# First stage of an attention and two gated layers: loads spread over the levels, idle matmuls ahead of the first, own products behind the last keys

**Profile.** One profiled execution on the slowest core, in us unless ns is written; L12 is line 12 of the kernel. 1 busy time (PEld: TensorE's weight loads), 2 busy tenths in 40 slices (PEclk: granted clock), 3 DMA queues, 4 the chain that ended last, 5 costly groups with the idle time before them and its releaser, 6 DMA issues. The chain is left out here.

```text
span 1052.1 us, 25998 instructions
## 1 busy us (share of the span) xinstructions
PE 1026.8 (98%) x11322; PEld 889.2 (85%) x11322; DVE 524.7 (50%) x684; ACT 331.1 (31%) x557; POOL 249.3 (24%) x179
## 2 busy tenths in 40 slices
PE   6889999999999999999999999999999999999998
PEld 6778888888888888888888887888898988989888
DVE  5668845863675377538733222843506235062350
ACT  2333223132313221332233233633405235052340
POOL 3635521560255035405520121410000000000000
PEclk9989999999999999999999999999999999999999
DMA  9340041015012300320000401211010010100000
GB/s 344 152 182 3 33 147 66 2 37 177 32 33 76 107 32 33 111 72 32 32 2 31 151 1 60 77 60 45 8 34 19 15 45 5 30 25 15 15 1 29
DMA packets 21984, 62.35 MB, mean 59 GB/s; under 512 B 2816, under 2 KB 6272, under 8 KB 21888
## 3 DMA queue, kind: packets, MB, share of 16 engines
q1 hardware_dynamic: 21312, 59.72, 16.3%
q10 hardware_dynamic: 576, 1.20, 0.3%
HBM read 51.46 MB, written 9.44 MB: 58 GB/s over the span
## 5 line engine op out<-in xcount | busy, mean ns | idle before, releaser
L1298 DVE SCALAR_TENSOR_TENSOR sqr<-relu,sb_col 128x512 f32<-128x512 f32 x96 | 80.5, 840 | 207.6 <-ACT relu L1249 206.1
L1016 POOL TENSOR_TENSOR R<-R,arena 128x512 f32<-128x512 f32 x72 | 119.8, 1679 | 209.7 <-PE level_ps L378 200.8
L897 DVE TENSOR_TENSOR u_raw<-value_ps,u_raw 128x512 f32<-128x512 f32 x72 | 49.8, 691 | 156.1 <-PE value_ps L506 156.1
L698 ACT ACTIVATE u_raw<-gate_ps 128x512 f32<-128x512 f32 x72 | 43.1, 598 | 200.5 <-PE gate_ps L506 200.5
L1217 PE MATMUL o_ps<-wt_hi,g_lo 128*128 128x384 f32 x288 | 96.2, 334 | 0.0
L1217 PE MATMUL o_ps<-wt_hi,g_hi 128*128 128x384 f32 x288 | 96.2, 334 | 0.0
L1217 PE MATMUL o_ps<-wt_lo,g_hi 128*128 128x384 f32 x288 | 96.2, 334 | 0.0
L704 ACT ACTIVATE u_hi<-u_raw 128x512 fp32r<-128x512 f32 x72 | 45.5, 631 | 145.2 <-DVE u_raw L897 145.2
L518 PE MATMUL o_ps<-u_hi,wo_hi 128*128 128x512 f32 x216 | 88.7, 411 | 0.3
L506 PE MATMUL value_ps<-x_hi,w_hi 128*128 128x512 f32 x216 | 85.6, 396 | 0.0
L800 DVE TENSOR_TENSOR K<-K,arena 128x512 f32<-128x512 f32 x72 | 68.1, 957 | 34.2 <-PE level_ps L378 27.6
(11 more groups left out here) (159 smaller groups left out, 2135.8 us busy)
## 6 DMA issues: line engine op xcount, KB each, us to landing
kr_nat<-kr SPq DMA_DIRECT2D x11, 768.0 KB, 4.4
K<-kT SPq DMA_DIRECT2D x12, 512.0 KB, 5.1
arena<-wT SPq DMA_DIRECT2D x12, 512.0 KB, 4.4
R<-rT SPq DMA_DIRECT2D x10, 512.0 KB, 3.6
v_sb<-v SPq DMA_DIRECT2D x12, 384.0 KB, 5.0
w_raw<-wgv SPq DMA_DIRECT2D x12, 384.0 KB, 15.5
x_scratch<-x_sb SPq DMA_DIRECT2D x18, 256.0 KB, 2.3
x_raw<-x_scratch SPq DMA_DIRECT2D x6, 768.0 KB, 4.5
```

Source lines behind the costliest of these rows:

```text
L698: act.activation(u[:, f % 2], gate_ps[:], ACT.Silu).then_inc(silu_done, 1)
L897: dve.tensor_tensor(u[:, f % 2], value_ps[:], u[:, f % 2], ALU.mult).then_inc(u_done, 1)
L1016: pool.tensor_tensor(q, q, decay(blk, l, 0), ALU.mult).then_inc(rmul_done, 1)
L1298: dve.scalar_tensor_tensor(out=sq[f % 2][:], in0=relu[f % 2][:], scalar=sb_col[:, 0:1], in1=relu[f % 2][:], op0=ALU.mult, op1=ALU.mult).th ...
```

**Starting point.**

- median of 3 runs: 1054.85 us (1053.62 to 1057.44)
- the profiled execution: 1053.84 us, its span 1052.1 us
- TensorE busy: 1026.8 us, 98% of the span
- VectorE, ScalarE, GpSimd busy: 524.7, 331.1, 249.3 us
- first pairs of keys and queries: at 7.46 us
- key products of the last level but one end: at about 46 us
- second reading of the state ends: at about 69.5 us
- first matmul of the gated layer: at 77.71 us
- moved by DMA in the first 85 us: 17.85 MB

**Reference program.**

```python
# r, k, v, w: (4, 8, 768, 48); u: (8, 48)
state = np.zeros((B, H, D, D))
for t in range(S):
    cur = einsum('bhd,bhe->bhde', u[None] * kt, vt)
    y[:, :, t] = einsum('bhd,bhde->bhe', rt, state + cur)
    state = wt[:, :, :, None] * state + einsum('bhd,bhe->bhde', kt, vt)

x = y.transpose(0, 2, 1, 3).reshape(3072, 384)
xn = x / sqrt(mean(x * x, -1) + 1e-6) * rms_g
g = xn @ w_gate                                 # 384 x 1536
x = (g / (1 + exp(-g)) * (xn @ w_val)) @ w_out  # 1536 x 384

h = maximum(x @ w_in, 0)                        # 384 x 2048
out = (s * (h * h) + b) @ w_out2                # 2048 x 384
```

**Change tried.** It alters stage 0 only, and the order of loads around it.

- The sync queue loads three of the twelve weight pieces at once; the natural-layout tiles wait for level 1, the values and two pieces for level 2, three pieces for levels 3 and 4, two pieces of the output weights for level 5. Everything of stage 1, and the weights left, waits for the second reading of the state (`y_done` 2), with keys and queries first.
- TensorE begins with 11 idle matmuls on a cleared tile; within the levels one idle matmul follows a block instead of two, and none the very first; around the turns of x there are 9 and 3 instead of 12 and 5.
- VectorE no longer converts the masks (they come as bytes), clears `near` in two parts, does the last key products of both blocks ahead of the last decays, puts the own products (`first_own_products`) behind these, and the first `lower_weights` behind the states.
- ScalarE splits two pieces of the output weights after the keys have left PSUM, not before `place_near`.

```diff
-    ZEROED, POOL_ZEROED = 1, 1
+    ZEROED, POOL_ZEROED = 2, 1
+    zeros = near_flat[:, 0:P]
@@ sync
-        load_keys(0, 0)
-        load_decay(0, 0)
-        load_keys(0, 1)
-        load_decay(0, 1)
+        for blk in range(2):
+            load_keys(0, blk)
+            load_decay(0, blk)
         sp.dma_start(u_b[:], a["u"].partition_broadcast(P)).then_inc(const_in, 16)
         sp.dma_start(g_col[:], a["g"]).then_inc(const_in, 16)
-        load_natural(0)
-        load_natural(1)
-        load_values(0, 0)
-        load_values(0, 1)
-        for f in range(F1):
-            sp.dma_start(w_raw[:, f] ..., a["wgv"][f]).then_inc(weights_in[f], 16)
-        for j in range(WO_PIECES):
-            sp.dma_start(wo_raw[:, 2 * j:2 * j + 2] ..., a["wo"][...]).then_inc(wo_in[j], 16)
-        for s in range(NSB):
+        for f in range(3):
+            load_weights(f)
+        for blk in range(2):
+            sp.wait_ge(level_done, level_no(0, 1, blk))
+            load_natural(blk)
+        for blk in range(2):
+            sp.wait_ge(level_done, level_no(0, 2, blk))
+            load_values(0, blk)
+            load_weights(3 + blk)
+        for f in range(5, 8):
+            sp.wait_ge(level_done, level_no(0, 3, 1) + f - 5)
+            load_weights(f)
+        for j in range(2):
+            sp.wait_ge(level_done, level_no(0, 5, j))
+            load_out_weights(j)
+        sp.wait_ge(y_done, 2)
+        for blk in range(2):
+            load_keys(1, blk)
+            load_queries(1, blk)
+        for blk in range(2):
+            load_decay(1, blk)
+        load_weights(8)
+        load_out_weights(2)
+        load_natural(2)
+        load_values(1, 0)
+        load_values(1, 1)
+        for f in range(9, F1):
+            load_weights(f)
+            load_out_weights(f - 6)
+        for s in range(1, NSB):
             if s >= 2:
                 store(s - 2)
-            if s > 0:
-                load_natural(2 * s + 1)
+            load_natural(2 * s + 1)
@@ tensor
-        def keep_busy(n, ps):
+        def keep_busy(n, ps, tile=eye[:]):
             for _ in range(n):
-                pe.matmul(ps[:, 0:P], eye[:], eye[:], start=True, stop=True, skip_group_check=True)
+                pe.matmul(ps[:, 0:P], tile, tile, start=True, stop=True, skip_group_check=True)
         def first_attention():
-            pe.wait_ge(eye_in, 16)
+            pe.wait_ge(zeroed, 1)
+            keep_busy(11, value_ps, zeros)
             for l in range(LV - 1):
                 for blk in range(2):
                     level(0, l, blk)
-                    keep_busy(2, value_ps)
+                    if l == 0 and blk == 1:
+                        pe.wait_ge(eye_in, 16)
+                    if l > 0 or blk == 1:
+                        keep_busy(1, value_ps)
...
             turn_x(0, range(0, C))
-            keep_busy(12, gate_ps)
+            keep_busy(9, gate_ps)
             turn_x(0, range(C, CH))
-            keep_busy(5, gate_ps)
+            keep_busy(3, gate_ps)
@@ scalar, first_attention
             for f in range(8):
                 upper_weights(f)
-            for j in range(2):
-                upper_out_weights(j)
             place_near(0)
             place_far(0, [0])
             for n in range(CH):
                 keys_out(0, n)
             place_far(0, [1])
+            for j in range(2):
+                upper_out_weights(j)
@@ vector, place
-                dve.wait_ge(masks_done, 1)
+                dve.wait_ge(masks_in, 16)
+                dve.wait_ge(zeroed, ZEROED)
@@ vector, first_attention
                     multiply_keys(0, l, blk)
-                    if l == 0 and blk == 0:
-                        dve.wait_ge(masks_in, 16)
-                        dve.tensor_copy(masks ..., masks_f[:]).then_inc(masks_done, 1)
-                        dve.wait_ge(zeroed, ZEROED)
...
-            first_own_products()
             for blk in range(2):
                 multiply_keys(0, LV - 1, blk)
+            for blk in range(2):
                 double_decay(0, LV - 1, blk)
+            first_own_products()
             sum_alpha(0)
-            lower_weights(0)
             for n in range(CH):
                 advance_state(0, n)
+            lower_weights(0)
...
-        dve.memset(near[:], 0.0).then_inc(zeroed, 1)
+        dve.memset(zeros, 0.0).then_inc(zeroed, 1)
+        dve.memset(near_flat[:, P:], 0.0).then_inc(zeroed, 1)
```

More of the change, by code:

```diff
@@ L165, in attention_and_gated_phase @@
         eye = sb("eye", [P, P])
-        masks_f = sb("masks_f", [P, NEAR * HALF])
         masks = sb("masks", [P, NEAR, HALF], U8)
@@ L186, in attention_and_gated_phase @@
     tiles_ps = level_ps[:].rearrange("p (n t) -> p n t", t=HALF)
+    near_flat = near[:].rearrange("p j b t -> p (j b t)")
+    zeros = near_flat[:, 0:P]
     near_tiles = near[:].rearrange("p j b t -> p (j b) t")
@@ L227, in attention_and_gated_phase @@
     x1_in = sem("x1_first_in")
-    zeroed, masks_done, pool_zeroed, eps_done = sem("zeroed"), sem("masks_done"), sem("pool_zeroed"), sem("eps_done")
+    zeroed, pool_zeroed, eps_done = sem("zeroed"), sem("pool_zeroed"), sem("eps_done")
     level_done, kt_done, half_done, y_done, upd_done, xt_done = (
@@ L322, in store, with load_weights, load_out_weights @@
                 sp.dma_start(x1_dram[g][:, j], x1_sb[j][:]).then_inc(x1_out[j], 16)
-        load_keys(0, 0)
-        load_decay(0, 0)
-        load_keys(0, 1)
-        load_decay(0, 1)
+        def load_weights(f):
+            sp.dma_start(w_raw[:, f].rearrange("p j k m -> p (j k m)"), a["wgv"][f]).then_inc(weights_in[f], 16)
+        def load_out_weights(j):
+            sp.dma_start(wo_raw[:, 2 * j:2 * j + 2].rearrange("p f d -> p (f d)"),
+                         a["wo"][:, j * PIECE:(j + 1) * PIECE]).then_inc(wo_in[j], 16)
@@ L328, in _ @@
+        for blk in range(2):
+            load_keys(0, blk)
+            load_decay(0, blk)
         sp.dma_start(u_b[:], a["u"].partition_broadcast(P)).then_inc(const_in, 16)
         sp.dma_start(g_col[:], a["g"]).then_inc(const_in, 16)
-        load_natural(0)
-        load_natural(1)
-        load_values(0, 0)
-        load_values(0, 1)
-        for f in range(F1):
-            sp.dma_start(w_raw[:, f].rearrange("p j k m -> p (j k m)"), a["wgv"][f]).then_inc(weights_in[f], 16)
-        for j in range(WO_PIECES):
-            sp.dma_start(wo_raw[:, 2 * j:2 * j + 2].rearrange("p f d -> p (f d)"),
-                         a["wo"][:, j * PIECE:(j + 1) * PIECE]).then_inc(wo_in[j], 16)
@@ L761, in _ @@
         act.dma_start(eye[:], a["c_eye"]).then_inc(eye_in, 16)
-        act.dma_start(masks_f[:], a["c_masks"]).then_inc(masks_in, 16)
+        act.dma_start(masks[:], a["c_masks"]).then_inc(masks_in, 16)
         act.dma_start(R[1][:], a["rT"][1]).then_inc(r_in[1], 16)
@@ L968, in first_attention @@
                     multiply_keys(0, l, blk)
-                    if l == 0 and blk == 0:
-                        dve.wait_ge(masks_in, 16)
-                        dve.tensor_copy(masks[:].rearrange("p l f -> p (l f)"), masks_f[:]).then_inc(masks_done, 1)
-                        dve.wait_ge(zeroed, ZEROED)
                     if l < NEAR:
@@ L1358, in constants @@
         masks[:, l] = (s % SUB // (2 * m) == t // (2 * m)) & (s % (2 * m) < m)
-    return {"c_masks": masks.reshape(P, -1), "c_eye": np.eye(P, dtype=np.float32)}
+    return {"c_masks": masks.astype(np.uint8), "c_eye": np.eye(P, dtype=np.float32)}
 def by_channel(t):
```

**Estimate beforehand.** The prediction took the first stage's chain of small steps as the path, with TensorE pacing its levels, then VectorE if the clock holds. Terms 11 + 1 + 3.9 + 2 - 2 made 16 us: 1039 us, range 1032 to 1048.

**After the run.** Change in run time: -0.61%.

The changed kernel takes 1049.08 us (median of 6 runs, 1046.46 to 1050.33) against 1054.90 us before (6 runs, 1053.62 to 1057.44): the ratio is 0.9939, 95% interval 0.9923 to 0.9955. It is faster by 0.6%, about 6 us, where 16 were forecast.

A forecast was written before the change was run, and what follows sets the result against it.

The forecast's parts named there:

- That the first stage is the path, and TensorE nearly gapless behind it: Small steps until the first gated matmul at 77.71 us, TensorE nearly gapless after; first-stage savings are saved at the end.
- The levels, 11 us: First-stage attention levels: one idle matmul less per block, and a raised clock that holds, were to win 11 us.
- the bound of 15.7 us: Most the levels could win if VectorE sets the pace: 38.76 us stretch, 24.61 busy, less a 1.5 us mask cast.
- Own products, 1 us: Between levels and first reading, on VectorE: only the 0.95 us weight split moved behind the states counts, 1 us won.
- The stall of 3.9 us in the second reading: TensorE's wait for "issue" in the second state reading should go, as next tiles load after it: 3.9 us won.
- The tail, 2 us: Before the gated layer: twelve slow idle matmuls hold back the second turn, inputs ready at about 73.1; 2 us back.
- New stalls, 2 us: Next-stage keys and decays land just as their level wants them; 2 us of new stalls allowed as a loss.

**Why the forecast of 16 us was wrong, step by step.**

The main cause of the measured gain is this: TensorE gets through the attention levels of the first stage sooner, at its slow clock (granted 0.50, 1.2 GHz, from 11 to 38 us, with TensorE busy for 26.02 of 27). Two parts of the change do it. One idle matmul less per block takes blocks from 3.01 to 2.59 us; with the second one put back, the gated layer starts 3.2 us later and the kernel takes 1054.32 us against 1049.08. And the loads spread over the levels keep TensorE from waiting for "issue"; with the loads of the kernel before, 5.4 us of such waits come in place of 0.5, the gated layer starts 5.9 us later and the kernel takes 1052.59 us. The idle matmuls in front of level one bring nothing: without them it takes 1044.56 us. By the ratios to the kernel before, each taken beside its own run, these differences are 5.7, 3.0 and 3.9 us. They do not add up to the gain, as the parts act on each other and the second layer differs by up to 3.3 us between these kernels.

- **That the first stage is the path, and TensorE nearly gapless behind it**: right as far as the stage goes. The first gated matmul came 7.47 us sooner and the second layer 7.3 us sooner. Of that 1.6 us were lost in the second layer, where the clock fell to 0.52 from 687.0 to 690.4 us, behind a wait for VectorE of 2.2 us that stood in both kernels. A part of the kernel that the change doesn't touch was taken as constant, and it was not.

- **The levels, 11 us: the term that failed.** VectorE was done with the first six levels 5.95 us sooner, and the forecast gave 6 us for one idle matmul less at a slow clock; that these agree is luck. The forecast took 0.6 us a block, half of the 1.22 us that two idle matmuls take, but the step from block to block shrank only by 0.42 us (3.01 to 2.59), about 4.1 us in all. About 2 us more came from waits and delays that went, among them 1.4 us of "issue" of which 0.5 is left, and these the forecast did not count in the levels. The other 5 us of the 11 rested on the clock: raised in front, held through the levels, with VectorE then setting the pace. It was raised, and was lost from 11 us on, after TensorE had waited 4.36 us for the second block's queries. The forecast overlooked that wait, though the trace of before already had the second block at 11.58 us, released by the same load: no earlier start of the first block could move it. The Trainium skill, page "TensorE: Matmul & The Clock Gate", section "HAM oscillation — how this bites in real kernels", describes this, a wait on DMA that throttles the array again; the trace agrees, with 1.00 from 4 to 11 us, a wait of 4.36 us in it, and 0.50 from 11 to 38.

- **But that wait was not the whole of it.** With it filled by 18 idle matmuls the clock stayed at 1.00 to 21 us and then fell within the levels, to 0.50 from 22 to 45 us. And at the fast clock blocks came 2.24 us apart in place of 2.59: over four steps TensorE waited 1.15 us for VectorE and as long for "issue", and VectorE for GpSimd. A key product of 0.69 us took 1.78 beside GpSimd's query product: begun at 17.70 us, it ended at 19.48, 0.55 after that one's end at 18.93. The Trainium skill, page "SBUF — State Buffer", section "Terms", says that VectorE and GpSimd arbitrate for a shared port pair that one holds for a whole instruction while the other is blocked; these times agree with it. So the bound of 15.7 us, made from VectorE's busy time alone, counted a pace that VectorE did not reach. The forecast also read the worth of the clock from two unlike blocks: it set 1.93 us of pairs against 0.76, but the 0.76 are pairs of level six with half as many weights, 1.08 us at the slow clock. The pairs that took 1.93 took 1.13 at the fast one. The kernel as a whole took 1047.79 us, not clear of 1049.08. What a clock held through all the levels would bring was not tried.

- **Own products, 1 us**: about nothing. From the end of the levels to the first reading it took 11.55 us before and 11.72 after. VectorE was busy for 9.67 us of it in place of 11.27, the 0.95 us of the weight split being part of what went; the second own product, beside GpSimd's work in both kernels, took 2.47 us in place of 1.68. But VectorE now stood idle for 2.05 us in place of 0.28: the last key products, moved ahead of the own products, waited 0.74 and 1.00 us for TensorE's last pairs. That VectorE is busy for the whole stretch, as before the change, is what the forecast took over and what the new order ended.

- **The stall of 3.9 us in the second reading**: it went as forecast. That such waits come from the loads is shown, as 5.4 us of "issue" came back with the old ones, though in other places: 4.7 in the levels and only 0.7 in the readings. But its removal did not shorten the readings by as much (11.06 against 11.68 us), as they now run at 0.50 throughout, after a wait of 3.1 us for VectorE's states. That matters less than it seems: with this wait filled the readings ran at 1.00 and took 6.6 us, and the gated layer started at 70.44 us all the same, against 70.24. VectorE was busy for 6.40 of those 6.60 us, and TensorE then waited 1.89 and 2.63 us for it. The forecast took a stall's own length as its price, without asking what else runs beside it.

- **The tail, 2 us**: 1.07. From the end of the readings to the gated layer it took 7.19 us against 8.26; the idle matmuls no longer hold back the second turn, which now waits 0.41 us for VectorE. The forecast overlooked what it waits for: its inputs were ready at 73.1 us, but VectorE was reading the first turn's result until 74.3, and the second turn, which starts behind that in the changed kernel, started at 75.6.

- **New stalls, 2 us**: none in the changed kernel up to the second layer. They came with a second idle matmul per block, as 2.0 us of "issue" in the next stage's levels with a slow clock after it.

In sum 6.0 in place of 11 in the levels, 0.2 lost in place of 1 won behind them, 0.6 in place of 3.9 in the readings, 1.1 in place of 2 in the tail; and where 2 were allowed for new stalls, 0.2 lost in the gated layer and 1.6 in the second: 5.7, as measured.

**What stays open.** Why the idle matmuls in front cost 4.5 us is not settled. Eleven small ones in their place, as many instructions with hardly any work, took 1047.54 us, between 1044.56 without any and 1049.08. In the profiled executions only 0.8 us arise before the gated layer; most of the rest lies in the second layer, where all eight kernels do the same work and fall into three groups:

| second layer lasts | longest wait for VectorE | clock falls behind it | kernels |
|---|---|---|---|
| 401.4 us | 0.6 us | no | without idle matmuls in front; with the wait for the queries filled |
| 403.0 to 403.2 us | 2.2 us | no | before the change; with its loads; with two idle matmuls a block |
| 404.4 to 404.7 us | 2.2 us | yes | changed; with small idle matmuls in front; with the wait for the states filled |

The kernel with the wait for the queries filled has all idle matmuls in front and 18 more, and is in the first group: neither their number nor their work decides it by itself. Executions of one kernel differ too. Without the idle matmuls in front, three took 1044.5 us at a mean granted clock of 0.997 and one 1046.48 at 0.993. Why the long wait and the fall come or stay away with a change 680 us earlier is not known, and 1.6 to 3.3 us of a difference between these kernels can be of this kind.

**What to carry to other kernels.**

Idle matmuls that are to raise the clock are worth only what stands behind them without a gap: look for the first wait on a load after them, and for what the engine does then, before counting anything at the fast clock. Where the clock stays slow, idle matmuls between the steps are work on the path: the second one put back started the gated layer 3.2 us later. Spreading the loads was worth at least as much there, 5.9 us. And before a stall or a slow clock of one engine is priced, look whether another engine is busy for all of that stretch: here filling a wait made the readings 4.5 us shorter and the kernel no faster. Compare variants where the stage that was changed ends, too: the time of the whole kernel carried up to 3.3 us from a layer that no edit touched.

**What was not expected of the hardware.**

- The granted clock reads 1.00 ahead of its first change in a trace, with matmuls of the slow clock's length: pairs of 1.93 us at "1.00" before, and at 0.50 after, where a raised clock gives 1.14.
- A clock at 1.00 fell in the levels, with TensorE busy for 12.75 of the 16 us ahead of it (5 to 21 us); and it stayed at 0.50 over 27 us in which TensorE was busy for 26.02.
- Waits of TensorE for "issue" hang on when the loads are issued: 5.4 us up to the gated layer with the old loads, 0.5 with the new ones, and none listed without the idle matmuls in front. With the wait for the queries filled, and the same loads, 2.8 us came in the levels.
- VectorE and GpSimd hold each other up: a key product of 0.69 us took 1.78 when GpSimd's product was under way, and GpSimd's, 1.15 us alone, took 1.82 when a key product had begun 0.04 us ahead of it.
